# Gate logits as extra columns of the down product in an attention, FFN and experts kernel

**Profiler page.** One profiled execution on the slowest core, in us unless ns is written; L12 is line 12 of the kernel. 1 busy time (PEld: TensorE's weight loads), 2 busy tenths in 40 slices (PEclk: granted clock), 3 DMA queues, 4 the chain that ended last, 5 costly groups with the idle time before them and its releaser, 6 DMA issues. The chain is left out here.

```text
span 475.4 us, 10384 instructions
## 1 busy us (share of the span) xinstructions
PE 449.0 (94%) x3478; PEld 390.7 (82%) x3479; DVE 221.6 (47%) x563; ACT 177.5 (37%) x462; POOL 73.5 (15%) x81
## 2 busy tenths in 40 slices
PE   1789899999999999999999999999999999999992
PEld 1589889998998899899989987788778777777772
DVE  5868854462344434323224665853222222275751
ACT  2786625443333333353222443212222222453540
POOL 0312432230100000000000100211111111111111
PEclk9999999999999999999999999999999999999997
DMA  8998125310310231110025411291111111117200
GB/s 278 344 317 264 63 63 171 111 30 28 119 29 28 65 109 30 56 51 1 1 88 193 185 47 67 74 349 65 44 33 33 36 34 41 39 44 278 117 0 3
DMA packets 20674, 46.70 MB, mean 98 GB/s; under 512 B 3756, under 2 KB 7468, under 8 KB 20640
## 3 DMA queue, kind: packets, MB, share of 16 engines
q1 hardware_dynamic: 18240, 39.99, 24.8%
q0 software_dynamic: 2400, 6.24, 4.1%
HBM read 37.89 MB, written 9.96 MB: 101 GB/s over the span
## 5 line engine op out<-in xcount | busy, mean ns | idle before, releaser
L673 PE MATMUL bank<-x_hi,w_hi 128*128 128x256 f32 x432 | 127.4, 295 | 3.2 <-DVE w_lo L1159 2.6
L673 PE MATMUL bank<-x_hi,w_lo 128*128 128x256 f32 x432 | 122.2, 283 | 0.0
L673 PE MATMUL bank<-x_lo,w_hi 128*128 128x256 f32 x432 | 122.1, 283 | 0.0
L673 PEld LDWEIGHTS bank<-x_hi,w_hi 128*128 128x128 f32 x432 | 82.5, 191 | 6.3 <-DVE w_lo L1159 3.2
L673 PEld LDWEIGHTS bank<-x_lo,w_hi 128*128 128x128 f32 x432 | 82.6, 191 | 0.0
L673 PEld LDWEIGHTS bank<-x_hi,w_lo 128*128 128x128 f32 x432 | 82.5, 191 | 0.0
L1632 POOL TENSOR_TENSOR probs<-probs,rowinv 128x480 f32<-128x480 f32 x24 | 23.7, 987 | 183.5 <-DVE rowinv L1144 183.5
L1361 DVE TENSOR_TENSOR u_lo<-bank,u_hi 128x512 fp32r<-128x512 f32 x28 | 19.3, 691 | 66.1 <-ACT u_hi L1008 66.1
L1012 ACT ACTIVATE up<-bank 128x512 f32<-128x512 f32 x28 | 16.8, 599 | 76.1 <-PE bank L790 57.6
L976 ACT COPY h_a<-bank 128x256 f32<-128x256 f32 x36 | 13.4, 372 | 84.5 <-PE bank L673 84.5
L1673 POOL DMA_INDIRECT rows<-x_rows,index_next x16 | 16.6, 1040 | 182.9 <-DVE index_next L1366 121.2
(11 more groups left out here) (240 smaller groups left out, 787.2 us busy)
## 6 DMA issues: line engine op xcount, KB each, us to landing
e_raw<-experts_dram SPq DMA_DIRECT2D x24, 512.0 KB, 7.8
w_raw<-ffn_w_dram SPq DMA_DIRECT2D x7, 768.0 KB, 12.5
v_w<-v_dram SPq DMA_DIRECT2D x24, 192.0 KB, 2.8
k_all<-k_all_dram SPq DMA_DIRECT2D x8, 400.0 KB, 4.5
q_t<-q_dram SPq DMA_DIRECT2D x24, 128.0 KB, 3.6
x_rows<-y_rows SPq DMA_DIRECT2D x12, 256.0 KB, 2.7
out_dram<-y_rows SPq DMA_DIRECT2D x12, 256.0 KB, 2.7
v_nat<-v_nat_dram SPq DMA_DIRECT2D x3, 512.0 KB, 7.4
```

The source lines that it names most:

```text
L673: mm = pe.matmul(ring_of(gr, n)[:, 0:GT], w_parts[a][:, f, (w * KD + k) * P:(w * KD + k + 1) * P], x_parts[c][:, gr % XS, k, :], start=i = ...
```

**Starting point.**

| | before |
|---|---|
| time, median of 3 (us) | 477.01 (476.43 to 478.77) |
| profiled execution: time, span (us) | 477.27, 475.4 |
| granted TensorE clock, mean | 0.995 |
| TensorE matmul busy | 449.0 us, 94% |
| VectorE, ScalarE, GpSimd busy | 47%, 37%, 15% |
| turning y inside the groups (L709), 100 to 320 us | 36 instructions, 6.8 us busy |
| products with the gate (L716), 100 to 320 us | 72 instructions, 8.6 us busy |
| HBM read | 37.89 MB |

**Reference program.**

```python
# attention: 2 batches x 8 heads, 768 positions, 64 wide; local window 16
# and the maxima (keys) and means (values) of blocks of 32
x = attention(q, k, v)                     # 1536 tokens x 512
# dense FFN, 512 -> 768 -> 512
h = np.maximum(np.maximum(x @ w1, x @ w2), x @ w3)
y = h @ w_out
# experts
do_compute = (y @ w_skip) > 0
logits = y @ w_gate                        # 8 experts
e = argmax(logits);  g = softmax(logits)[e]
out = y + g * (relu(y @ moe2_w1[e]) @ moe2_w2[e])   # where do_compute, else y
```

**Patch.** The logits are y @ gate = h @ (w_out @ gate). The product w_out @ gate (768 x 9) is made once on the chip, in group 0, from a turned copy of w_out that eight loads of 192 KB bring in, and is put as 10 more columns behind the 512 of w_out. Each half of w_out @ gate is four products of 384 columns with 32 stationary columns, one on each of the array's four column groups, and then three small products with a selection matrix that add the four parts. The down product of a tile is now two units of 256 and 266 columns; the transposes of y, the copies of it and the products with the gate are gone. `early_choice` on VectorE moves into step 23.

```diff
-UNITS = UPS + TPG
+DOWNS = OUTS * TPG          # OUTS = 2
+UNITS = UPS + DOWNS
...
+            def load_turned_out():
+                sp.wait_ge(v_nat_summed, 1)
+                for i in range(2 * KD):
+                    sp.dma_start(wo_t[i][:], dram["wo_t"][i]).then_inc(wo_t_in, 16)
...
+                if gr == 0 and n == 13:
+                    gate_partial(0)
+                if gr == 0 and n == 15:
+                    gate_sum(0)
+                    gate_partial(1)
+                if gr == 0 and n == 17:
+                    gate_sum(1)
...
+            def gate_partial(j):
+
+                if j == 0:
+                    pe.wait_ge(wo_t_in, 2 * KD * 16)
+                    pe.wait_ge(gate_w_in, 2 * 16)
+                for k in range(KD):
+                    mm = pe.matmul(ps_gate_part[32 * k:32 * k + 32, :], gate_w[:, k, :], wo_t[j * KD + k][:],
+                                   start=True, stop=True)
+                mm.then_inc(gate_part_done, 1)
+
+            def gate_sum(j):
+
+                pe.wait_ge(gate_part_copied, j + 1)
+                for c in range(KF // 2):
+                    mm = pe.matmul(ps_gate_rows[:, KF // 2 * j + c, :], gate_part[:, c * P:(c + 1) * P], gate_sel[:],
+                                   start=True, stop=True)
+                mm.then_inc(gate_rows_done, 1)
...
-            def down_unit(gr, t, last=False):
-                bank_free(gr, UPS + t)
+            def down_unit(gr, d, last=False):
+
+                t, half = d // OUTS, d % OUTS
+                bank_free(gr, UPS + d)
+                a_, n_ = half * HALF, HALF + half * NG
...
                     for a, c in MM3:
-                        mm = pe.matmul(ring_of(gr, UPS + t), h_parts[a][:, k, t * P:(t + 1) * P],
-                                       w_parts[c][:, KF + k // 3, k % 3 * DM:(k % 3 + 1) * DM],
-                                       start=i == 0, stop=i == 3 * KF - 1)
+                        mm = pe.matmul(ring_of(gr, UPS + d)[:, 0:n_], h_parts[a][:, k, t * P:(t + 1) * P],
+                                       (wo_hi, wo_lo)[c][:, k, a_:a_ + n_], start=i == 0, stop=i == 3 * KF - 1)
                         i += 1
-                    if last and t == 1 and k % 2 and k < 4:
-                        tail(gr, k // 2)
-                    if last and t == 1 and k == 4:
-                        tail(gr, 2)
+                    if last and k == 0:
                         turn_rows(0)
...
-            def tail(gr, i):
...
-                    for k in range(2):
-                        c = 2 * (i % 3) + k
-                        mm = pe.transpose(ps_turn[:, k, :], y_rows[t][:, c * P:(c + 1) * P], ident[:])
-                    mm.then_inc(turned, 1)
...
-                    for k in range(KD):
-                        mm = pe.matmul(ps_logits[:, t, :], y_t[:, k, :], gate_w[:, k, :],
-                                       start=k == 0, stop=k == KD - 1)
-                    mm.then_inc(logits_done, 1)
...
                 if n >= UPS:
-                    t = n - UPS
+                    t, half = (n - UPS) // OUTS, (n - UPS) % OUTS
                     act.wait_ge(unit_done, UNITS * gr + n + 1)
+                    if half == 1:
+                        act.copy(logits[:, TPG * gr + t, :], ring_of(gr, n)[:, HALF:HALF + NL]).then_inc(logits_kept, 1)
                     at_least(act, y_stored[t], 32 * gr)
-                    act.copy(y_rows[t][:], ring_of(gr, n)).then_inc(y_done, 1)
+                    act.copy(y_rows[t][:, half * HALF:(half + 1) * HALF], ring_of(gr, n)[:, 0:HALF]
+                             ).then_inc(y_done, 1)
...
+                if g == STEPS - 1:
+                    early_choice()
```

More of the change, by code:

```diff
@@ L36 @@
 WCH = 3 * KD * P
+OCH = DM + 16
+HALF = DM // 2
+FHALF = FF // 2
 WPIECES = KF + 2
+OUTS = 2
 THIRD = WCH // 3
@@ L46 @@
 UPS = 3 * KF
-UNITS = UPS + TPG
+DOWNS = OUTS * TPG
+UNITS = UPS + DOWNS
 NT = T // P
 NE = 8
+NL = NE + 1
+NG = NE + 2
 EF = 1024
@@ L93, in program @@
         TABLES = at["top"]
-        w_hi = place("w_hi", [P, WPIECES, WCH], F32R)
+        w_hi = place("w_hi", [P, KF, WCH], F32R)
+        wo_hi = place("wo_hi", [P, KF, OCH], F32R)
         at["w_raw"] = at["top"]
-        w_lo = place("w_lo", [P, WPIECES, WCH], F32R)
-        w_raw = place("w_raw", [P, WPIECES, WCH], F32, "w_raw")
+        w_lo = place("w_lo", [P, KF, WCH], F32R)
+        wo_lo = place("wo_lo", [P, KF, OCH], F32R)
+        w_raw = place("w_raw", [P, KF, WCH], F32, "w_raw")
+        wo_raw = place("wo_raw", [P, KF, OCH], F32, "w_raw")
         ATTENTION = at["top"]
@@ L128, in program @@
         v_all = [place(f"v_all{i}", [P, S], F32, "v_all") for i in range(2)]
-        assert at["top"] <= ATTENTION + 4 * SET
+        wo_t = [place(f"wo_t{i}", [P, FHALF], F32, "v_all") for i in range(6)]
+        assert max(at["top"], at["v_all"]) <= ATTENTION + 4 * SET
         at["top"] = at["block"] = ATTENTION + 4 * SET
@@ L148, in program @@
         ident = place("ident", [P, P])
-        gate_w = place("gate_w", [P, KD, NE + 1])
-        logits = place("logits", [P, NT, NE + 1])
+        gate_w = place("gate_w", [P, KD, 32])
+        gate_sel = place("gate_sel", [P, NG])
+        at["early_a"] = at["top"]
+        wo_t += [place(f"wo_t{i}", [P, FHALF]) for i in range(6, 2 * KD)]
+        gate_part = place("gate_part", [P, FHALF])
+        EARLY_END = at["top"]
+        logits = place("logits", [P, NT, NL])
         y_rows = [place(f"y_rows{i}", [P, DM]) for i in range(TPG)]
-        y_t = place("y_t", [P, KD, P])
         rows = place("rows", [P, DM])
@@ L165, in program @@
         place_of = place("place_of", [P, NT, 2])
-        at["early_a"], at["early_b"], at["early_c"] = ROWS_KEEP, R_LO, ROWS_KEEP + 4 * DM
+        at["early_b"], at["early_c"] = R_LO, ROWS_KEEP + 4 * DM
         a_lmax = place("a_lmax", [P, ET], F32, "early_a")
@@ L213, in program @@
         a_slot_gate = place("a_slot_gate", [P, EB])
-        assert at["early_a"] <= ROWS_KEEP + 4 * DM and at["early_b"] <= R_LO + 4 * DM, at
+        assert at["early_a"] <= EARLY_END and at["early_b"] <= R_LO + 4 * DM, at
         at["tables"] = TABLES
@@ L298, in program @@
         ps_outs = [bank[i][:, 0:GT] for i in (3, 4)]
-        ps_turn = bank[4][:, 0:2 * P].rearrange("p (k n) -> p k n", k=2)
-        ps_turn4 = bank[5][:].rearrange("p (k n) -> p k n", k=KD)
-        ps_logits = bank[4][:, 2 * P:2 * P + TPG * (NE + 1)].rearrange("p (t n) -> p t n", t=TPG)
+        ps_gate_part = bank[4][:, 0:FHALF]
+        ps_gate_rows = bank[4][:, FHALF:FHALF + KF * NG].rearrange("p (k n) -> p k n", k=KF)
         ps_ring = [bank[i] for i in (6, 7, 1)]
@@ L343, in program @@
         y_done = sem("y_done")
+        wo_t_in, gate_part_done, gate_part_copied = sem("wo_t_in"), sem("gate_part_done"), sem("gate_part_copied")
+        gate_rows_done, gate_rows_hi, gate_rows_lo = sem("gate_rows_done"), sem("gate_rows_hi"), sem("gate_rows_lo")
         y_stored = [sem(f"y_stored{i}") for i in range(TPG)]
-        turned, turned_copied = sem("turned"), sem("turned_copied")
-        logits_done, logits_kept = sem("logits_done"), sem("logits_kept")
+        logits_kept = sem("logits_kept")
         routed = sem("routed")
@@ L382, in total_blocks @@
             return eng.value_load(totals[0:1, 0:1], min_val=0, max_val=MAXB)
-        TURNS = (1, 3, 7, 9)
         EARLY_SPLIT = (8, 9, 11, 12, 14, 15, 17)
@@ L389, in program @@
         FIRST = PPB
-        CUTS = (2, 5, 8, 11, 14, 16, 19)
-        FIRST_CUTS = (0, 2, 4, 6, 9, 11, 14, 16, 19)
+        CUTS = (2, 5, 8, 11, 14, 16, 20)
+        FIRST_CUTS = (0, 2, 4, 6, 9, 11, 14, 16, 20)
         KEY_MAX = {2 * PPB + i: PPB + i for i in range(PPB)}
@@ L435, in raw_of, with high_of, low_of @@
         def raw_of(i):
-            return w_raw[:, i, :]
+            return w_raw[:, i, :] if i < KF else wo_raw[:, 3 * (i - KF):3 * (i - KF) + 3, 0:DM]
+        def high_of(i):
+            return w_hi[:, i, :] if i < KF else wo_hi[:, 3 * (i - KF):3 * (i - KF) + 3, 0:DM]
+        def low_of(i):
+            return w_lo[:, i, :] if i < KF else wo_lo[:, 3 * (i - KF):3 * (i - KF) + 3, 0:DM]
         @block.sync
@@ L471, in load_weights @@
             def load_weights(i):
-                sp.dma_start(raw_of(i), dram["ffn_w"][i]).then_inc(raw_w_in[i], 16)
+                piece = dram["ffn_w"][i]
+                if i >= KF:
+                    piece = piece.rearrange("p (k n) -> p k n", k=3)
+                sp.dma_start(raw_of(i), piece).then_inc(raw_w_in[i], 16)
+            def load_turned_out():
+                sp.wait_ge(v_nat_summed, 1)
+                for i in range(2 * KD):
+                    sp.dma_start(wo_t[i][:], dram["wo_t"][i]).then_inc(wo_t_in, 16)
             def store_rows(gr):
                 for t in range(TPG):
-                    sp.wait_ge(y_done, TPG * gr + t + 1)
+                    sp.wait_ge(y_done, OUTS * (TPG * gr + t + 1))
                     for dst in (x_rows, out):
```

(89 more changed lines are left out.)

**Effect.** The edit saved 2.3% of the run time.

The kernel after takes 466.71 us (median; 465.97 to 467.71) against 477.04 for the kernel before: a ratio of 0.977, 95% interval 0.975 to 0.980, or 10.3 us less. The forecast was 469.3 us in a range of 466 to 473. The profiled execution of after took 465.97 us with a span of 464.1, 11.3 less than that of before; it is the fastest of the four of its kernel, which is why the spans differ by more than the medians.

What follows compares the result with a forecast made beforehand. The prediction took TensorE to bound the kernel where the change acts. Its terms, 16.4 + 1 - 3.7 - 4 - 1.3 - 0.5, gave about 8 us saved: 469.3 us, range 466 to 473.

Steps and rivals of the forecast that it cites:

- tail work: Two transpose pairs and eight gate instructions per tile leave TensorE's stream: 1.37 us a tile, 16.4 us saved for twelve.
- TensorE bounds the stretch: FFN and attention: TensorE, busy 94% of the span, has hardly any gaps, so removed work saves almost one for one.
- The early choice on VectorE: The early choice made on VectorE was claimed to lie off the path; no cost was given.
- The gate columns behind w_out: Down products become halves of 256 and 266 columns: 0.017 us more for each of 216 products, 3.7 us added.
- half a microsecond for waits: Waits of the new chain for w_out times the gate were expected to add half a microsecond.
- The product of w_out and the gate: Made once as 16 float32 instructions of 384 columns: 3 to 6 us, less with column-group overlap; 4 us taken.
- The six sums: Adding the parts of w_out times the gate: 12 instructions of 0.106 us, 1.3 us added.
- change-over: Passage to the experts: earlier turn of the first block's rows and logits without a turn save about a microsecond.
- The loads of turned w_out: Strongest risk: 1.6 MB sit in the load queue ahead of later loads and TensorE waits in group 0; no size.
- softmax chain: Part of the risk: without TensorE's filler, attention steps wait for their softmax chain, which ends at 480 us.

**Why the prediction was right, and where its sum was off.**

**The main cause is the tail work taken off a full TensorE stream.** Four transposes of y and four float32 products with nine gate columns for each of twelve tiles were removed. Put back into the new kernel as dead work, with all else left new, they made it 15.3 us slower (481.99 against 466.71 us), 4.7 us slower than the kernel before. The prediction had 16.4 us for them, from the distances between starts in one step, 0.44 + 0.93 us a tile. Over all such places in the traces it is 0.44 + 0.89, 16.0 us for twelve tiles, in the old kernel and in the new one with the tails put back; the products put back alone made the kernel 10.6 us slower, which leaves 4.7 for the transposes.

**TensorE bounds the stretch, so busy time comes off one for one.** Right. Its busy time fell by 11.8 us and the profiled span by 11.3, at 94% busy in both. ScalarE's copies of the turned tiles, which are gone, were not what mattered: putting back TensorE's part alone, without them, took away more than the whole saving. The early choice on VectorE, which the prediction put off the path, is not quite off it: TensorE sits idle for 0.97 us until its places are there, and did for 0.73 us in the old kernel.

**The gate columns behind w_out: 0.017 us for each of 216 products, 3.7 us.** Nearly right. 256 and 266 columns took 0.1179 and 0.1244 us against 0.2286 for 512, 0.0137 more, 3.0 us. The halving by itself, tried on the old kernel, cost 4.2 us where the pace gives 2.4, because a half-wide product reaches the last part of h too early: 0.9 us of waiting for the low part of h, which the new kernel has too, and because of other waits that were taken apart only in part. The prediction had half a microsecond for waits.

**The product of w_out and the gate: 4 us.** This is the term that was most mis-sized. It took 2 x 0.78 = 1.6 us. The prediction named overlap of the column groups and then took a figure with little of it: without overlap the same instructions took 5.4 us. That is the kernel with the four parts on one column group, where the sixteen instructions took 2 x 2.69 us and the kernel 470.96 us, 4.25 more. An instruction of 384 columns is 0.336 us alone, nearly twice the 0.18 us that the pace of the split products gives (384/256 x 0.12), and 0.0975 us when four go side by side. The Trainium skill, "TensorE: Matmul & The Clock Gate", Part 3: Packing small matmuls — row/col tiling, says that such products run concurrently and gives 2.38 times for three column tiles; the runs here agree that they overlap and show 3.4 times for four. By "FP8 and Floating Point Precision" of the Trainium skill, TensorE Precision Notes, true FP32 takes four passes; the trace agrees: each product is two instructions, and each of them takes about twice as long a column as one of the split products.

**The six sums: 1.3 us.** Right: 0.66 + 0.58 = 1.2 us.

**About a microsecond saved at the change-over.** Half right. The wait of 0.9 us ahead of the first expert product went away, and the new wait for the low part of h, also 0.9 us, took its place. Net nothing.

**The loads of turned w_out as a risk.** They landed by 48.2 us and were wanted at 54.15. The attention steps did not wait for their softmax chain either: the idle time of TensorE before the turns of the probabilities is 2.4 us in both kernels.

**What was not in the sum.** Two gains came with the rewriting and not with its idea. First, the up products, of 256 columns, went at 0.1191 us instead of 0.1196, 1296 x 0.0005 = 0.7 us. Moving w_lo, the low part of the weights, by 384 bytes in the old kernel (and what stands behind it by 768) produced that pace too (0.1191), while moving only what stands behind w_lo, x among it, did not (0.1196). Second, the expert loop, with the same instructions, was 1.7 us shorter in the profiled runs (125.1 against 126.8 us from the fifth turn of rows to the last). The waits of TensorE's weight load at the head of the loop, from the trace of the old kernel:

```profile
PEld bank L790 <- issue: 3.8, 10, 0.4
```

and of the new one:

```profile
PEld bank L826 <- issue: 2.2, 10, 0.3
```

1.6 us over ten passes, 0.16 each. One such head in the old kernel and one in the new, in TensorE's timeline:

```profile
364.86 0.39 PE L800 MATMUL pair<-e_hi,u_lo 128*128 x1
365.20 0.49 PE L790 MATMUL bank<-e_hi,r_hi 128*128 x1
365.53 0.39 PE L790 MATMUL bank<-e_lo,r_hi 128*128 x1
```

```profile
354.90 0.39 PE L836 MATMUL pair<-e_hi,u_lo 128*128 x1
355.13 0.44 PE L826 MATMUL bank<-e_hi,r_hi 128*128 x1
355.41 0.39 PE L826 MATMUL bank<-e_lo,r_hi 128*128 x1
```

From the last product of a pass to the second of the next it is 0.67 us in the old kernel and 0.51 in the new. It goes with the instruction stream ahead of the loop: 3.8 to 3.9 us in all three kernels with the old stream of products, also where only SBUF addresses were moved, and 2.2 to 2.5 in all five with another stream, also (2.3) the old kernel with nothing but halved down products. Why, was not tried. "Runtime: NRT & Kernel Launch" of the Trainium skill, Instruction fetch mechanics, says that a taken branch to a target outside the two pages of instructions then held breaks the sequential prefetch; that would fit, and no run here shows it.

The account in us: tails -16.0; wider and halved down products +3.0; w_out @ gate +1.6 and sums +1.2; wait for h_lo +0.9 and wait before the experts -0.9; pace of the up products -0.7; heads of the loop -1.6. Together -12.5, against -11.3 in the profiled spans and -10.3 in the medians (interval about -9.6 to -12.1). A microsecond and more of the other sign stays unassigned, 0.2 us of it the longer wait for the early choice. The forecast's -8 was short by the 2.4 us of the gate product, the 2.3 us of the two side gains and the 0.7 us of the wider down products, and what went the other way (the unassigned microsecond, the tails by 0.4, the change-over and waits by 0.5) covered part of that. The direction and the main term were earned; that the measured 466.71 us still lies within the range, near its lower end of 466, owes something to errors that cancelled.

**What to carry to other kernels.**

Where a linear map follows a product, fold it into the product's weights and take its few columns along: ten more columns in a product cost 0.0065 us each time (0.1244 against 0.1179), 0.12 us a tile, while nine columns as products of their own cost 0.89 us a tile. Such narrow float32 instructions follow each other 0.112 us apart, hardly closer than products with 256 columns of the split kind (0.12); why was not tried. Price a small product of its own by the distance between starts around it, the slower next start included; and price products on different column groups as side by side. When a product is cut in half, look at who feeds its last part: it is reached in half the time.

**What the runs showed of the hardware that was not expected.**

- Moving w_lo, the low part of the weights, by 384 bytes and what stands behind it by 768 changed the pace of 256-column products from 0.1196 to 0.1191 us and that of 512-column products from 0.2286 to 0.2319 us; moving only what stands behind w_lo by 768 bytes changed neither.
- The same loop, with the same instructions inside, costs 0.13 to 0.17 us more or less at each head (3.8 to 3.9 us of idle weight load over ten heads, or 2.2 to 2.5), by what stands in the instruction stream ahead of it.
- Float32 instructions of 384 columns: 0.336 us alone on one column group, 0.0975 us each on four, where four of them start within 0.02 us.
